# Full-height gram products in a fused delta-rule and mixture-of-experts kernel

## The diff under test

`kbT` gets a second slot for each head pair and is cleared once at the start: the slot of head r of a pair holds that head's rows 64r to 64r+63, and zeros in the other half. ScalarE fills it with two copies of 64 partitions in place of one of 128. Each gram product now takes all 128 partitions of `kbT` and `kqT`; the zeros take out the other head of the pair. The number of products (8 a step) and their columns (256) stay. Bank j now holds head pair j rather than the heads of one parity of two pairs, so each bank is written by two consecutive products, and the waits are spread over the four banks; the mask writes two neighbouring heads rather than every second one.

```diff
@@ -44,7 +44,7 @@
 REG = (E - 1) * CAP + NT * P
 PADC = REG // P * 3
 CONST_IN = 16 * 9
-CONST_OK = 5 + 3 + LEVELS - 1
+CONST_OK = 5 + 4 + LEVELS - 1
 NO_TOKEN = 1 << 20
 HERON = 1.3731 * 2.0 ** 63
 RT_PICK = 0
@@ -102,7 +102,7 @@
     kn = sa("kn", [P, H, 64])
     kb = [sa(f"kb{i}", [P, H, 64]) for i in range(2)]
     kqT = [sa(f"kqT{i}", [P, NPAIR, 2, P]) for i in range(2)]
-    kbT = sa("kbT", [P, NPAIR, P])
+    kbT = sa("kbT", [P, NPAIR, 2, P])
     BA = sa("BA", [P, 3, H, P])
     XF = sa("XF", [P, H, P])
     CT = sa("CT", [P, H, P], F16)
@@ -379,8 +379,9 @@
             for t in range(2 * m, 2 * m + 2):
                 pool.indirect_dma_start(out=reg_d, out_offset=bass.IndirectOffsetOnAxis(ap=slot[:, t:t + 1], axis=0), in_=pay[:, t, :], in_offset=None).then_inc(scat, 16)
 
+        pool.memset(kbT[:, :, :, :], 0.0).then_inc(const_ok, 1)
         pool.wait_ge(const_in, CONST_IN)
-        pool.wait_ge(const_ok, 5)
+        pool.wait_ge(const_ok, 6)
         squares(0)
         pool.memset(St[:, :, :, :], 0.0).then_inc(const_ok, 1)
         pool.tensor_copy(mI16[:, :], mI[:, :]).then_inc(const_ok, 1)
@@ -537,7 +538,7 @@
             wait(dve, nl_ok, 2 * g)
             for j in (2 * hf, 2 * hf + 1):
                 wait(dve, gram_ps, 4 * g + j + 1)
-                nc.vector.tensor_tensor(BA[:, 0:a + 1:a, 4 * hf + j % 2:4 * hf + 4:2, :], ps[4 + j][:, :].rearrange("p (h a t) -> p a h t", h=2, a=2),
+                nc.vector.tensor_tensor(BA[:, 0:a + 1:a, 2 * j:2 * j + 2, :], ps[4 + j][:, :].rearrange("p (h a t) -> p a h t", h=2, a=2),
                                         mU[:, :].unsqueeze(1).unsqueeze(1).to_broadcast([P, 2, 2, P]), ALU.mult).then_inc(ba_ok, 1)
             wait(dve, ba_ok, 4 * g + 2 * hf + 2)
             nc.vector.tensor_tensor(CT[:, hs, :], mNI[:, :].unsqueeze(1).to_broadcast([P, 4, P]), BA[:, 0, hs, :], ALU.subtract).then_inc(ct_ok, 1)
@@ -765,7 +766,10 @@
 
         def scaled_transposed(g):
             wait(act, kT_ps, 2 * g + 2)
-            nc.scalar.copy(kbT[:, :, :], pD[:, :].rearrange("p (h t) -> p h t", h=4)).then_inc(kT_ok, 1)
+            for r in range(2):
+                rows = slice(64 * r, 64 * r + 64)
+                ins = nc.scalar.copy(kbT[rows, :, r, :], pD[rows, :].rearrange("p (h t) -> p h t", h=4))
+            ins.then_inc(kT_ok, 1)
 
         def first_inverse(g, hf):
             wait(act, x0_ps, 2 * g + hf + 1)
@@ -821,7 +825,7 @@
             nc.scalar.activation(sgp[:, :, :], dif[:, :, :], ACT.Sigmoid)
             nc.scalar.activation(sgn[:, :, :], dif[:, :, :], ACT.Sigmoid, scale=-1.0).then_inc(exp_ok, 1)
 
-        act.wait_ge(const_ok, 5)
+        act.wait_ge(const_ok, 6)
         keys_transposed(0)
         scaled_transposed(0)
 
@@ -956,22 +960,21 @@
                 mm = pe.matmul(pD[:, 2 * p * D:2 * (p + 1) * D], kqT[cg % 2][:, p, 0, :], St[:, cg % B, p, :], start=True, stop=True)
             mm.then_inc(ks_ps, 1)
 
-        def gram(g, q):
+        def gram(g, j):
             par = g % 2
-            if q == 0:
+            if j == 0:
                 wait(pe, kT_ok, 2 * g + 2)
                 wait(pe, q_in[par], 32 * (g // 2 + 1))
                 wait(pe, er_ok, 2 * g)
+            elif j == 1:
                 wait(pe, xf_ok, 2 * g - 1)
+            elif j == 2:
+                wait(pe, xf_ok, 2 * g)
             else:
-                wait(pe, xf_ok, 2 * g)
                 wait(pe, rp_ok, g)
-            for i in range(2):
-                for r in range(2):
-                    rows = slice(64 * r, 64 * r + D)
-                    mm = pe.matmul(ps[4 + 2 * q + r][:, 256 * i:256 * i + 256], kbT[rows, 2 * q + i, :], kqT[par][rows, 2 * q + i, :, :].rearrange("p a t -> p (a t)"), start=True, stop=True)
-                    if i == 1:
-                        mm.then_inc(gram_ps, 1)
+            for r in range(2):
+                mm = pe.matmul(ps[4 + j][:, 256 * r:256 * r + 256], kbT[:, j, r, :], kqT[par][:, j, :, :].rearrange("p a t -> p (a t)"), start=True, stop=True)
+            mm.then_inc(gram_ps, 1)
 
         def first_inverse(g, hf):
             wait(pe, xt1_ok, 2 * g + hf + 1)
@@ -1122,8 +1125,8 @@
                     pe.wait_ge(cnt_ok, routed(s - 1) + 1)
                 keys_state(cg)
             if g is not None:
-                gram(g, 0)
-                gram(g, 1)
+                for j in range(4):
+                    gram(g, j)
             fill(0)
             if g is not None:
                 first_inverse(g, 0)
```

## What the kernel has to compute

```python
# q, k, v: [4, 8, 768, 48]   beta: [4, 8, 768]
def _attn_ref(q, k, v, beta):
    k_n = k / (np.linalg.norm(k, axis=-1, keepdims=True) + 1e-06)
    state = np.zeros((B, H, D, D), dtype=np.float32)
    for t in range(S):
        kt, vt, bt = (k_n[:, :, t], v[:, :, t], beta[:, :, t, None])
        y[:, :, t] = np.einsum('bhd,bhde->bhe', q[:, :, t], state)
        v_old = np.einsum('bhde,bhd->bhe', state, kt)
        state = state + bt[:, :, :, None] * np.einsum('bhd,bhe->bhde', kt, vt - v_old)
    return y
def _moe_ref(x, w_gate, w_val, w_out):      # x: [3072, 384], d_ff 1536
    gate = 1.0 / (1.0 + np.exp(-(x @ w_gate)))
    return (gate * (x @ w_val)) @ w_out
# then _moe2_ref: each token goes to the best of 8 experts (384 -> 1024 -> 384),
# relu between, times the softmax weight of that expert
```

## Baseline

| | before |
|---|---|
| time, median of 3 | 1402.88 us |
| time of the profiled execution | 1403.3 us |
| its span | 1401.6 us |
| mean granted TensorE clock | 0.986 |
| TensorE products busy | 1295.3 us (92%) |
| VectorE, ScalarE, GpSimd busy | 578.5, 438.2, 435.7 us |
| gram products, L972 | 384 records, 50.2 us busy |

### Its profile

How to read it: one execution, slowest core, us unless ns; L and a number is a source line. 1 busy time by engine, 2 the same in 40 slices (tenths; PEclk the granted TensorE clock), 3 DMA queues, 4 the chain that set the end, 5 groups by cost and what they waited for, 6 DMA issues and landing times.

```text
span 1401.6 us, 28256 instructions
## 1 busy us (share of the span) xinstructions
PE 1295.3 (92%) x11527; PEld 1061.4 (76%) x11527; DVE 578.5 (41%) x1427; ACT 438.2 (31%) x980; POOL 435.7 (31%) x471
## 2 busy tenths in 40 slices
PE   4889999999999999999999999999469999999996
PEld 4567888988888988889888889999435555555553
DVE  1555444555555464645555554533401111111111
ACT  0445334433433434344434333332111111111110
POOL 4565322332333333323323332312222222222210
PEclk9999999999999999999999999999779999999999
DMA  4232000000100000000000000005331333311100
GB/s 138 76 96 63 18 18 30 13 30 19 30 19 25 14 28 18 19 30 13 30 18 30 18 24 13 19 2 192 112 108 52 104 119 121 124 35 34 34 25 1
DMA packets 42796, 66.89 MB, mean 48 GB/s; under 512 B 6345, under 2 KB 34929, under 8 KB 42672
## 3 DMA queue, kind: packets, MB, share of 16 engines
q1 hardware_dynamic: 36944, 54.19, 12.1%
q0 software_dynamic: 5728, 10.91, 2.7%
HBM read 55.29 MB, written 11.16 MB: 47 GB/s over the span
## 4 chain that ended last, share of the span: by engine, by line
PE 82%; DVE 10%; issue 3%; ACT 2%; POOL 1%; DMA 0%; SPq 0%; POOLq 0%; DVEq 0%
PE ps L1062 22%; PE ps L1225 12%; PE ps L1235 11%; PE ps L1074 8%; PE ps L997 3%; PE ps L1027 3%; PE ps L1035 3%; PE ps L1000 2%; DVE BA L540 2%; DVE MP L549 2%; PE ps L972 2%; PE ps L1244 2%; PE ps L1033 2%; PE ps L989 2%; PE ps L956 1%
## 5 line engine op out<-in xcount | busy, mean ns | idle before, releaser
L1062 PE MATMUL ps<-xh,wgh 128*128 128x256 f32 x864 | 265.9, 308 | 0.0
L1062 PE MATMUL ps<-xl,wgh 128*128 128x256 f32 x864 | 243.6, 282 | 0.0
L1062 PE MATMUL ps<-xh,wgl 128*128 128x256 f32 x864 | 243.0, 281 | 0.0
L374 POOL TENSOR_TENSOR gl<-sg,gh 128x256 fp32r<-128x256 f32 x144 | 105.3, 731 | 394.6 <-ACT gh L811 394.6
L1225 PE MATMUL ps<-W,xsT 128*128 x372 | 170.0, 607 | 1.8 <-issue 1.0
L1062 PEld LDWEIGHTS ps<-xh,wgh 128*128 128x128 f32 x864 | 164.0, 190 | 8.1 <-issue 6.9
L1235 PE MATMUL ps<-W,hT 128*128 x496 | 165.1, 486 | 0.9 <-ACT hT L924 0.9
L1062 PEld LDWEIGHTS ps<-xl,wgh 128*128 128x128 f32 x864 | 164.6, 191 | 0.0
L1062 PEld LDWEIGHTS ps<-xh,wgl 128*128 128x128 f32 x864 | 163.8, 190 | 0.0
L572 DVE TENSOR_TENSOR sg<-sg,ps 128x256 f32<-128x256 f32 x144 | 60.5, 420 | 216.5 <-ACT sg L807 216.5
L1235 PEld LDWEIGHTS ps<-W,hT 128*128 128x128 f32 x496 | 94.2, 190 | 73.0 <-issue 15.5
(11 more groups left out here) (182 smaller groups left out, 2342.9 us busy)
## 6 DMA issues: line engine op xcount, KB each, us to landing
W<-w_dram SPq DMA_DIRECT2D x16, 1536.0 KB, 11.1
kin<-kv_dram SPq DMA_DIRECT2D x24, 192.0 KB, 2.5
kqT<-qT_dram SPq DMA_DIRECT2D x48, 96.0 KB, 2.5
vin<-kv_dram SPq DMA_DIRECT2D x24, 192.0 KB, 2.4
x_dram<-x2r SPq DMA_DIRECT2D x24, 192.0 KB, 2.0
woT<-woT_dram SPq DMA_DIRECT2D x1, 2304.0 KB, 9.0
stage<-w_gate_dram SPq DMA_DIRECT2D x6, 384.0 KB, 3.2
stage<-w_val_dram SPq DMA_DIRECT2D x6, 384.0 KB, 3.5
```

Source lines behind the costliest of these rows:

```text
L374: pool.tensor_tensor(gl[n % 2][:, :], gp[n % 2][:, :], gh[n % 2][:, :].bitcast(F32), ALU.subtract).then_inc(gl_ok, 1)
L1062: mm = pe.matmul(ps[n % 2][:, kind * TB:(kind + 1) * TB], w[:, kind, a, cs], v[m % 2][:, a, :], start=(a == 0 and x == 0), stop=(a == KT - ...
```

## A guess before measuring

TensorE was taken to set the pace (721.99 of 755.00 us busy). Net 0.95 us a step over 21 full steps, 20 us, plus perhaps 1 us for the first three: 1402.9 + 21 = 1424 us, between 1413 and 1435.

## Timing with the edit

The edit cost 1.1% of the run time.

The changed kernel takes 1418.08 us (1417.28 to 1419.41, 4 runs) against 1403.09 us for the kernel before on the same chip. The ratio is 1.0111, 95% interval 1.0096 to 1.0126: 15.0 us slower.

A forecast was written before the change was run, and what follows sets the result against it.

The forecast's parts named there:

- What hid part of it: TensorE's XTs wait behind the slice after the gram, 0.46 to 0.66 us, would vanish, absorbing about 0.55 us a step.
- The second ScalarE copy: ScalarE's 0.61 us copy of kbT becomes two, a step's end before its use; claimed to add nothing.
- The mis-sized term: Gram products on TensorE: 16 passes one at a time, 3.45 us against 1.97, adding 1.5 us a step.
- the first steps: The first three steps, with little product work, were to add perhaps 1 us together.
- The rival: Gram passes 0.12 us apart by pipelining, not pairing: mask freed 0.5 us earlier a step, about 1392 us; faster given 0.06.

## Looking back

### Why the prediction was right, and where its sum was off

**The main cause.** The kernel takes 1418.08 us in place of 1403.09 because its gram products (the products of the scaled keys with keys and queries, 16 passes a step) no longer run two at a time. Before the change, the two heads of a pair sat in different halves of the array's rows, and TensorE ran their 48-row passes side by side. The full-height passes take turns, one every 0.216 us, and the gram, from its start to the start of the next product, went from 1.93-1.98 to 3.30 us a step. Height as such costs nothing: one record lasts 376 ns at 48 rows and 379 ns at 128. With all products still 48 rows high, but all read from the same half of the rows, the passes also started one every 0.216 us, the gram took 3.65 us, and each step at full clock 1.07 us more than before. That kernel kept the old order of the output banks. Losing the second half of the rows is thus enough for the whole loss, without the new order of the banks; two halves with the new order were not tried.

The trace of the kernel before shows the pairs: the gram's first two passes start 7 ns apart (587.095 and 587.102 us), the last two 36 ns, and most pairs start 0.216 us after the one before (0.320 for the second, 0.236 for the sixth). The traces also show what the prediction worked out from 592 and 376 ns. Before the change, the 512-column passes of L1225 last 592 ns and mostly start 0.429 us apart; after it, the 256-column passes of the gram last 379 ns and start 0.216 us apart. The difference is 163 ns in both, the part of each record that overlaps the next, and 256 columns more add 0.213 us. One 256-column pass at a time thus takes 0.216 us, forecast as 0.21, and the passes after the change do not pair up: no two of them start closer than 0.215 us (the first two of a gram 0.245 apart).

**What hid part of it.** TensorE used to wait for VectorE's XTs behind the slice that follows the gram. The prediction let this wait take up about 0.55 of the 1.5 us added a step. It took up more, of less. From gram start to the first product that needs XTs went from 3.76 to 4.55 us, 0.79 more, while the gram lasts 1.32 to 1.37 more and the weight loads and products just behind it another 0.09. The difference, 0.62 to 0.67 us, is the wait that vanished. (The profile's 0.46 us for it counts from the end that it shows for the product before, 590.40 us.) XTs came 0.13 us later, where 0.1 was forecast (3.71 and 3.84 us after the gram's start), and is now ready 0.7 us before TensorE comes for it. That wait is used up: with four more full-height passes in every step the kernel took 19.3 us more, where 24 times four passes of 0.216 us make 20.7. TensorE's other waits in the main stretch stayed as they were (21.9 us for MP in both kernels).

**The second ScalarE copy.** It was put at nothing, and it costs nothing: with the wide kbT, its clearing and the two copies, but the old products, the kernel took 1403.09 us against 1402.77.

**The mis-sized term.** The forecast was 0.95 us a step and 21 us in all. Measured are 0.71 us a step (38.38 to 39.09, 38.49 to 39.20), 14.0 us over the 20 steps from the fourth gram to the last, and 15.0 us in the medians. The two profiled executions are 17.3 us apart: 1.3 us of that come before the fourth gram and 2.0 behind the last one. There 0.8 us is one longer wait for a DMA (14.8 against 14.0), and the first step alone took 30.35 to 31.27 us in executions with the old products, so these ends hold differences between executions as well. The prediction's 1 us for the first steps can't be told from them.

The term that was off is the added gram time. It was put at 3.45 - 1.97 = 1.5 us, and the two numbers are of different kinds: 3.45 is 16 pass times alone, while the measured 1.97 held more than its passes. 8 pairs at 0.216 us are 1.73 us, and the rest lies in longer gaps at the start and the end of the 48-row passes. Measured, the gram grew by 1.32 to 1.37 us. The other 0.1 us of the miss is the hidden part, 0.65 where 0.55 was taken. TensorE's weight loads show the gap at the end. Before the change:

```profile
587.98 0.76 PEld L972 LDWEIGHTS ps<-kqT,kbT 48*128 48x128 f32 x8 [0.15 <-issue]
589.07 0.19 PEld L1062 LDWEIGHTS ps<-xh,wgh 128*128 128x128 f32 x1 [0.33 <-issue]
```

and after it:

```profile
596.63 3.33 PEld L976 LDWEIGHTS ps<-kqT,kbT 128*128 128x128 f32 x16
599.98 0.19 PEld L1065 LDWEIGHTS ps<-xh,wgh 128*128 128x128 f32 x1
```

A gap of 0.33 us before the first full-height load has become 0.02. At the way in, the last key-state product and the first gram pass start 0.21 us apart before, 0.11 us after, and the second round of passes starts 0.32 us behind the first before, 0.25 after. With all 48-row passes in one half these gaps are as before the change (0.21 and 0.32 us at the way in, 0.31 at the way out), so they come with the 48-row passes and not with their pairing. The change thus gave back about 0.17 us at the way in and 0.19 at the way out (the start of the last pass and that of the next product were 0.31 us apart and are 0.03 now, but 0.09 of this is paid right behind). The sum left both out. The two ways to run one pass at a time show the same: from the last key-state product to the first product with XTs, with no wait in either, it is 5.03 us for 16 passes of 48 rows in one half and 4.67 us for 16 at full height, 0.36 us apart.

**The other side.** The rival, that passes follow each other at 0.12 us by plain pipelining, would have made the kernel faster. It falls with the products read from one half: same height, same count, 3.65 us in place of 1.93 to 1.98.

### What to carry to other kernels

Zero-padding a short contraction to full height gave up the work of two row halves in parallel here: 1.73 us of pass time a step became 3.45, though single records last the same. Compare the starts of neighbouring records, not their durations. What the kernel lost, 0.71 us a step, is that difference less 0.36 us of gaps around the 48-row passes and less the wait that followed at the same place; beyond that wait nearly every pass counted, in a stretch that TensorE bounds (19.3 of 20.7 us). A measured block includes the gaps at its start and its end (here 0.36 us more with the split rows), so a block worked out from pass times must be compared with pass times, or given its own gaps.

### What was unexpected of the hardware

- The two row halves ran out of program order. With four passes of one half of the rows ahead of four of the other in the program, twice, they still started in pairs (13 to 14 ns apart for the first eight), the gram took 2.03 us against 1.93 to 1.98 and the kernel 1402.93 us against 1402.77. The signals of the fourth and the eighth pass of the program came with the same pair. Alternating the halves in the program was not needed for pairing.
- The granted clock fell while TensorE worked. With the same 48-row passes one after another in a single half, it went to 0.50 within or right after the gram in 13 of 24 steps, which cost about 1.5 us in most of them and about 20 of the 47 us of that kernel. With the two halves side by side, or at full height, the clock of the main stretch stayed at 1.00; of these, the kernel with 20 full-height passes a step had TensorE just as busy. The main stretch of the kernel with one half, then of the one with 20 passes:

```profile
126.00:905.00 779.00, 754.79 (x8042) 704.79 (x8040) 398.94 (x1004) 294.40 (x685) 247.70 (x267) 0.97 0.07 21
126.00:905.00 779.00, 754.74 (x8228) 714.17 (x8229) 403.51 (x1013) 309.37 (x711) 251.42 (x271) 1.00 0.07 21
```

From 412.80 us of that kernel on, the profile has TensorE busy for 3.40 of 3.40 us at a clock of 1.00, with 48-row passes one by one, up to 416.20 us; at 416.77 us the clock fell. Why the clock fell, and why in 13 steps and not in all, was not tried.
